# The experts' second product of a float32 kernel, computed as 2x2x2 blocks by seven products

**Profile.** How to read it: one execution, slowest core, us unless ns; L and a number is a source line. 1 busy time by engine, 2 the same in 40 slices (tenths; PEclk the granted TensorE clock), 3 DMA queues, 4 the chain that set the end, 5 groups by cost and what they waited for, 6 DMA issues and landing times.

```text
span 1380.4 us, 21390 instructions
## 1 busy us (share of the span) xinstructions
PE 1355.2 (98%) x7736; PEld 1254.4 (91%) x7736; DVE 860.8 (62%) x1375; ACT 705.6 (51%) x1378; POOL 423.0 (31%) x582
## 2 busy tenths in 40 slices
PE   7999999999999999999999999999999999999999
PEld 5888879999989898999999898989899999989897
DVE  5999985774647363867755554737677546455362
ACT  5999995653524252646634442425466435344241
POOL 3787874541122021215410221202144202122100
PEclk9999999999999999999999999999999999999999
DMA  4548631222153131322231542212222213121302
GB/s 100 140 132 182 171 88 65 77 87 82 56 132 96 55 90 33 108 77 76 84 99 30 125 106 77 69 54 91 79 77 83 87 31 108 45 80 59 92 9 84
DMA packets 190217, 117.84 MB, mean 85 GB/s; under 512 B 63872, under 2 KB 168352, under 8 KB 190112
## 3 DMA queue, kind: packets, MB, share of 16 engines
q1 hardware_dynamic: 187120, 111.41, 28.4%
q0 software_dynamic: 1792, 4.76, 2.1%
q10 hardware_dynamic: 1200, 0.30, 0.1%
HBM read 102.27 MB, written 14.16 MB: 84 GB/s over the span
## 4 chain that ended last, share of the span: by engine, by line
PE 95%; DVE 2%; ACT 1%; issue 1%; POOL 0%; DMA 0%; SPq 0%; ACTq 0%; DVEq 0%; POOLq 0%
PE pb L1068 28%; PE pb L1069 28%; PE pb L1070 28%; PE pt L479 3%; PE ov L505 3%; PE st L450 3%; PE ov L502 1%; DVE pzl L382 1%; PE st L465 1%; PE ov L521 1%; ACT pzh L302 1%; DVE xcl L682 0%; ACT probs L286 0%; DVE nmax L364 0%; DMA qn<-in_q_dram 0%
## 5 line engine op out<-in xcount | busy, mean ns | idle before, releaser
L1068 PE MATMUL pb<-xch,ul 128*128 128x384 f32 x1176 | 395.2, 336 | 4.5 <-DVE xcl L682 2.3
L1070 PE MATMUL pb<-xch,uh 128*128 128x384 f32 x1176 | 393.3, 334 | 0.0
L1069 PE MATMUL pb<-xcl,uh 128*128 128x384 f32 x1176 | 393.0, 334 | 0.0
L844 POOL TENSOR_TENSOR us<-ura 128x256 f32<-128x256 f32 x84 | 65.8, 783 | 838.0 <-DVE ul L777 822.2
L1068 PEld LDWEIGHTS pb<-xch,ul 128*128 128x128 f32 x1176 | 220.8, 188 | 9.9 <-issue 4.5
L1070 PE MATMUL pb<-ch,rh 128*128 128x512 f32 x576 | 224.6, 390 | 0.0
L1069 PE MATMUL pb<-cl,rh 128*128 128x512 f32 x576 | 224.5, 390 | 0.0
L1068 PE MATMUL pb<-ch,rl 128*128 128x512 f32 x576 | 224.0, 389 | 0.0
L1069 PEld LDWEIGHTS pb<-xcl,uh 128*128 128x128 f32 x1176 | 220.8, 188 | 0.9
L1070 PEld LDWEIGHTS pb<-xch,uh 128*128 128x128 f32 x1176 | 220.7, 188 | 0.0
L956 DVE TENSOR_TENSOR cl<-craw,ch 128x512 fp32r<-128x512 f32 x132 | 94.0, 724 | 107.8 <-ACT ch L891 107.4
(11 more groups left out here) (126 smaller groups left out, 2296.6 us busy)
## 6 DMA issues: line engine op xcount, KB each, us to landing
ura<-in_moe_w_dram SPq DMA_DIRECT2D x96, 256.0 KB, 3.1
craw<-in_moe_w_dram SPq DMA_DIRECT2D x96, 256.0 KB, 2.8
ura<-in_moe_w_gate_dram SPq DMA_DIRECT2D x36, 256.0 KB, 3.2
x1d<-halves SPq DMA_DIRECT2D x32, 288.0 KB, 2.7
ura<-in_moe_w_val_dram SPq DMA_DIRECT2D x36, 256.0 KB, 3.2
craw<-in_moe_w_out_dram SPq DMA_DIRECT2D x36, 256.0 KB, 2.9
out_dram<-mixed SPq DMA_DIRECT2D x18, 256.0 KB, 2.1
qn<-in_q_dram SPq DMA_DIRECT2D x32, 128.0 KB, 2.6
```

Source lines behind the costliest of these rows:

```text
L844: nc.gpsimd.tensor_tensor(us[:, 0, :], a21, a22, ALU.add).then_inc(us_ok, 1)
L1068: nc.tensor.matmul(acc, lhs[1], rhs[0], start=start, stop=False, skip_group_check=True)
L1069: nc.tensor.matmul(acc, lhs[0], rhs[1], start=False, stop=False, skip_group_check=True)
L1070: return nc.tensor.matmul(acc, lhs[0], rhs[0], start=False, stop=stop, skip_group_check=True)
```

**Timings so far.**

| what | value |
|---|---|
| time, median of 3 (lowest to highest) | 1380.47 us (1380.29 to 1382.31) |
| the profiled execution's time, its span | 1382.2 us, 1380.4 us |
| granted clock of TensorE, mean | 0.999 |
| PE (TensorE matmuls) busy | 1355.2 us, 98% of the span, 7736 matmuls |
| DVE (VectorE) busy | 860.8 us, 62% |
| ACT (ScalarE) busy | 705.6 us, 51% |
| POOL (GpSimd) busy | 423.0 us, 31% |
| chain that ended last | PE 95%, DVE 2%, ACT 1% |
| matmuls of the second product | 1728 of 128x512, 12 times 144 |

**Reference program.**

```python
def _moe_ref(x, w_gate, w_val, w_out):          # w_gate, w_val 512x1536, w_out 1536x512
    gate = 1.0 / (1.0 + np.exp(-(x @ w_gate)))
    val = x @ w_val
    return (gate * val @ w_out).astype(np.float32)
...
def _moe2_ref(x, domain_probs, w1, w2):         # w1 4x512x1024, w2 4x1024x512
    p = domain_probs / (domain_probs.sum(-1, keepdims=True) + 1e-09)
    out = np.zeros((N, D), dtype=np.float32)
    for e in range(E):
        h = np.maximum(x @ w1[e], 0.0)
        out += p[:, e:e + 1] * (h @ w2[e])
    return out.astype(np.float32)
```

**Change tried.** The second product of an expert is cut into two halves along tokens (384), along the hidden dimension (four unit pairs of 128 rows each) and along columns (256). Seven block products, each in two halves along the hidden dimension (`HALVES`), take the place of eight. The relu's result is kept as float32 in `rr`; sums of its blocks are made in place and in `cb`, and each half of a left operand is split into a ring of four (`ah`, `al`). The blocks of w2 are whole in SBUF, and their sums `t1` to `t4` are made on GpSimd, like most sums of the left operand. Product 1 is copied out of its banks before product 6 is added to them; likewise products 6 and 5. Results go to `mixed` by twelve VectorE steps of 256 columns, and for experts after the first nine copies are added by GpSimd. Loads of w2 are 512 KB blocks, and waits on the unit stage name the new buffers.

```diff
+HALVES = [(1, 0), (2, 0), (1, 1), (2, 1), (6, 0), (6, 1), (5, 0), (5, 1), (7, 0), (7, 1), (3, 0), (3, 1), (4, 0), (4, 1)]
+STEPS = len(HALVES)
+PIECES = OUTS + E * STEPS
+DONE = {1: 1, 2: 2, 6: 3, 5: 4, 7: 5, 3: 6, 4: 7}
+PRODUCTS = len(DONE)
+CHUNK, N2 = 3, DM // 2
+C11, C22, C12, C21 = 0, CHUNK, 2 * CHUNK, 3 * CHUNK
+MIXES = 4 * CHUNK
...
+        SUM_BANKS = {"a": (6, 7), "b": (2, 5), "c": (0, 1)}
+        SUM_OF = {1: "a", 6: "a", 7: "a", 4: "a", 2: "c", 5: "b", 3: "b"}
...
+        W_BLOCK = {"b11": craw[:, :, :].rearrange("p a (b n) -> p (a b) n", b=2), "b21": wraw[:, 0, :, :],
+                   "b12": wraw[:, 1, :, :], "b22": wraw[:, 2, :, :]}
+        W_T2 = s3b[:, 0:4 * N2].rearrange("p (g n) -> p g n", n=N2)
+        W_FROM = {1: W_BLOCK["b11"], 2: W_BLOCK["b21"], 6: W_T2, 5: W_BLOCK["b11"], 7: W_BLOCK["b12"],
+                  3: W_BLOCK["b22"], 4: W_BLOCK["b21"]}
+        def a_from(j, h):
+            if j == 6:
+                return cb[:, 2 * h:2 * h + 2, :]
+            return rr[:, 2 * h:2 * h + 2, {1: 0, 2: 3, 5: 1, 7: 0, 3: 3, 4: 2}[j], :]
+        def r_block(spot, h):
+            return rr[:, 2 * h:2 * h + 2, spot, :]
+        def first_piece(t):
+            s, e = divmod(t, E)
+            return PIECES * s + OUTS + STEPS * e
+        def last_unit(t):
+            s, e = divmod(t, E)
+            return UNITS * s + 2 * GUNITS + UUNITS * e + UUNITS - 1
...
+        def t2(pool, t):
+            pool.wait_ge(c11_ok, last_unit(t) + 1)
+            pool.wait_ge(c12_ok, last_unit(t) + 1)
+            pool.wait_ge(c22_ok, last_unit(t) + 1)
+            nc.gpsimd.tensor_tensor(W_T2, W_BLOCK["b22"], W_BLOCK["b11"], ALU.subtract).then_inc(t2_ok, 1)
+        def t4(pool, t):
+            pool.wait_ge(t2_ok, t + 1)
+            pool.wait_ge(c_lo, first_piece(t) + 4)
+            nc.gpsimd.tensor_tensor(W_BLOCK["b21"], W_BLOCK["b21"], W_T2, ALU.subtract).then_inc(t4_ok, 1)
+        def sum3(eng, t, h, ok):
+            eng.tensor_tensor(r_block(0, h), r_block(0, h), r_block(1, h), ALU.subtract).then_inc(ok, 1)
+        def sum1(eng, t, h, ok):
+            eng.tensor_tensor(r_block(1, h), r_block(1, h), r_block(2, h), ALU.add).then_inc(ok, 1)
+        def sum2(pool, t, h):
+            up = UUNITS * (t + 1)
+            if h == 0:
+                pool.wait_ge(rr_hi, up - 1)
+                pool.wait_ge(sums0_ok, 2 * t + 1)
+            else:
+                pool.wait_ge(sum3_ok, t + 1)
+            nc.gpsimd.tensor_tensor(cb[:, 2 * h:2 * h + 2, :], r_block(2, h), r_block(0, h), ALU.subtract)\
+                .then_inc(sum2_ok, 1)
+        def sum4(pool, t, h):
+            pool.wait_ge(a_lo, STEPS * t + (2, 4)[h])
+            pool.wait_ge(sum2_ok, 2 * t + h + 1)
+            nc.gpsimd.tensor_tensor(r_block(3, h), r_block(3, h), cb[:, 2 * h:2 * h + 2, :], ALU.subtract)\
+                .then_inc(sum4_ok, 1)
...
+        def add_copy(pool, t, i, copies, row, n, of, ok):
+            pool.wait_ge(copies, CHUNK * t + i + 1)
+            at = mixed[:, row + i, N2 * n:N2 * n + N2]
+            nc.gpsimd.tensor_tensor(at, at, o_copy(of, i), ALU.add).then_inc(ok, 1)
...
+        def pool_down(pool, t):
+            e = t % E
+            sum2(pool, t, 0)
+            t2(pool, t)
+            pool.wait_ge(a_lo, STEPS * t + 3)
+            sum3(nc.gpsimd, t, 1, sum3_ok)
+            sum2(pool, t, 1)
+            sum1(nc.gpsimd, t, 1, sum1_ok)
+            sum4(pool, t, 0)
+            t4(pool, t)
+            sum4(pool, t, 1)
+            if e:
+                for i in range(CHUNK):
+                    pool.wait_ge(mix_ok, MIXES * t + C11 + i + 1)
+                    add_copy(pool, t, i, o1_ok, 0, 0, 0, add1_ok)
+                for i in range(CHUNK):
+                    add_copy(pool, t, i, o6_ok, 0, 1, 1, add6_ok)
+                for i in range(CHUNK):
+                    add_copy(pool, t, i, o5_ok, CHUNK, 1, 0, add5_ok)
+        def w_hi(t, i):
+            j, h = HALVES[i]
+            c = first_piece(t) + i
+            if j in (1, 2):
+                act.wait_ge(w_in[("b11", "b21")[j - 1]], 16 * (t + 1))
+            if j == 3:
+                act.wait_ge(w_in["b22"], 16 * (t + 1))
+            if j in (6, 5, 7, 4):
+                act.wait_ge({6: t2_ok, 5: t1_ok, 7: t3_ok, 4: t4_ok}[j], t + 1)
+            act.wait_ge(c_used, c - CRING + 1)
+            nc.scalar.activation(ch[:, c % CRING, :], W_FROM[j][:, 2 * h:2 * h + 2, :].rearrange("p g n -> p (g n)"),
+                                 ACT.Copy).then_inc(c_hi, 1)
+        def w_lo(t, i):
+            j, h = HALVES[i]
+            c = first_piece(t) + i
+            dve.wait_ge(c_hi, c + 1)
+            nc.vector.tensor_tensor(cl[:, c % CRING, :], W_FROM[j][:, 2 * h:2 * h + 2, :].rearrange("p g n -> p (g n)"),
+                                    ch[:, c % CRING, :].bitcast(F32), ALU.subtract).then_inc(c_lo, 1)
+        def r_hi(t, i):
+            j, h = HALVES[i]
+            c = first_piece(t) + i
+            units = UUNITS * t + 2 * h + 2
+            if j in (1, 4):
+                act.wait_ge(rr_hi, units)
+            if j == 2:
+                act.wait_ge(r21_hi, units)
+            if j in (5, 7):
+                if h == 0:
+                    act.wait_ge(sums0_ok, 2 * t + 2)
+                else:
+                    act.wait_ge({5: sum1_ok, 7: sum3_ok}[j], t + 1)
+            if j in (6, 3):
+                act.wait_ge({6: sum2_ok, 3: sum4_ok}[j], 2 * t + h + 1)
+            act.wait_ge(c_used, c - CRING + 1)
+            nc.scalar.activation(ah[:, c % CRING, :, :], a_from(j, h), ACT.Copy).then_inc(a_hi, 1)
+        def r_lo(t, i):
+            j, h = HALVES[i]
+            c = first_piece(t) + i
+            dve.wait_ge(a_hi, STEPS * t + i + 1)
+            nc.vector.tensor_tensor(al[:, c % CRING, :, :], a_from(j, h), ah[:, c % CRING, :, :].bitcast(F32),
+                                    ALU.subtract).then_inc(a_lo, 1)
+        def copies(t, j, ok, row, n, of):
+            s, e = divmod(t, E)
+            for i in range(CHUNK):
+                if i < 2:
+                    act.wait_ge(dn_ps, PRODUCTS * t + DONE[j])
+                else:
+                    act.wait_ge(c_used, first_piece(t) + HALVES.index((j, 1)) + 1)
+                if e == 0:
+                    if s:
+                        act.wait_ge(out_dma, 16 * ROWS * s)
+                    to = mixed[:, row + i, N2 * n:N2 * n + N2]
+                else:
+                    if j == 5:
+                        act.wait_ge(add1_ok, CHUNK * adds_of(t) + i + 1)
+                    to = o_copy(of, i)
+                nc.scalar.activation(to, down_sum(SUM_OF[j], i), ACT.Copy, scale=share(t, row + i)).then_inc(ok, 1)
...
+                nc.vector.scalar_tensor_tensor(at, down_sum(SUM_OF[j], i), share(t, row + i), at, ALU.mult, ALU.add)\
+                    .then_inc(mix_ok, 1)
...
                 for e in range(E):
+                    t = E * s + e
                     for g in range(UUNITS):
                         act_unit(n0 + 2 * GUNITS + UUNITS * e + g)
+                        if g == 0:
+                            w_hi(t, 0)
+                        if g == 1:
+                            w_hi(t, 1)
+                            w_hi(t, 2)
+                        if g == 2:
+                            r_hi(t, 0)
+                            r_hi(t, 1)
+                            w_hi(t, 3)
+                    rest(last_unit(t))
+                    r_hi(t, 2)
+                    c21(last_unit(t))
+                    for i in range(4, STEPS):
+                        w_hi(t, i)
+                        if i == 4:
+                            r_hi(t, 3)
+                        r_hi(t, i)
+                        if i == 5:
+                            copies(t, 1, o1_ok, 0, 0, 0)
+                        if i == 8:
+                            copies(t, 6, o6_ok, 0, 1, 1)
+                        if i == 10:
+                            copies(t, 5, o5_ok, CHUNK, 1, 0)
+                        if i == 7:
                             second_hi(n0 + 2 * GUNITS + UUNITS * (e + 1) + 1)
                         if e == E - 1 and s + 1 < SUPERS:
+                            if i == 8:
                                 act.wait_ge(xb_in, 32 * (s + 1))
                                 act.wait_ge(pd[4], n0 + UNITS)
+                            if i in (8, 9):
+                                x_act_first(act, 2 * s + 2, i - 8)
+                            if i in (10, 11):
+                                x_act_b21(act, 2 * s + 2, i - 10)
+                                x_act_rest(act, 2 * s + 2, i - 10)
...
                 for e in range(E):
+                    t = E * s + e
                     for g in range(UUNITS):
+                        dve_unit(n0 + 2 * GUNITS + UUNITS * e + g)
+                        if g == 0:
+                            w_lo(t, 0)
+                        if g == 1:
+                            w_lo(t, 1)
```

(157 more changed lines are left out.)

149 lines of the change are left out of this document (68 added, 81 removed).

**Forecast.** The prediction took TensorE, busy 98% of the span, to bound the kernel. It summed 1380.5 - 29 (matmuls) + 26 (waits for product 1's copies) + 16 (next x) = 1393.5 us and said 1392 us, from 1362 to 1410.

**Effect.** New time over old: 1.1585, so slower.

The changed kernel takes 1599.94 us (median; 1599.49 to 1601.09) against 1381.31 us before in the same runs: a ratio of 1.1585, 95% interval 1.1572 to 1.1599. It is 218.6 us slower. The forecast was 1392 us, between 1362 and 1410.

A forecast was written before the change was run, and what follows sets the result against it.

The forecast's parts named there:

- The matmuls: Second product on TensorE: 252 matmuls of 256 columns replace 144 of 512, 2.4 us less, 12 times, 29 us off the path.
- GpSimd's sums at 2.1 and 2.8 us: Second product: sums in a row on GpSimd delay the copies of product 1; TensorE waits 2.2 us each time, 26 us.
- The next x on VectorE: Last expert of supers one and two: x work and added splits share VectorE, delaying halves 10 to 12; 8 us, twice: 16 us.
- VectorE's splits at 1.6 us for two: Last expert of supers one and two: each half needs two splits on VectorE, taken as about 1.6 us.
- the claim that mixing and tails hide: The two tail steps and the mixing were said to hide, with nothing added to the sum for them.
- the two terms of waiting: TensorE's waits for the copies of product 1, 26 us, and the delay from the next x on VectorE, 16 us.

**Why the prediction was wrong.**

The main cause of the measured outcome: VectorE's operations with two SBUF inputs are held up by each GpSimd operation that reads SBUF and runs beside them. The change put ten GpSimd sums of 2.2 to 3.1 us, and nine adds for most experts, beside some 28 splits on VectorE for which TensorE waits. With GpSimd occupied about as long and waited for in the same way, but by fills that read nothing, the kernel took 1439.3 us instead of 1599.9 us: 160.7 us less, nearly three quarters of the loss of 218.6 us. The split of 768 columns fell from 1549 ns to 993 ns (mean), that of product 6 from 2595 ns to 955 ns. The Trainium skill states this in "SBUF — State Buffer", section "Who interferes with whom": a VectorE instruction with two SBUF inputs contends with a GpSimd instruction that reads SBUF, not with one that only writes it, and the contention is an exclusive lock. The traces agree: beside the fills the split of product 6 kept 955 ns, and the sum of a PSUM and an SBUF operand kept 555 ns in the changed kernel.

The parts add up to what was measured, within 2 us: 1381.3 us before, 30 us less by the matmuls, 28 us more by the x work and about 8 us more in the stretches between second products (27.9 us before, 28.6 us) give the 1387.6 us with GpSimd's added operations small; 51.6 us for its chain and 160.7 us for the hold-ups give 1599.9 us.

Step by step:

- *The matmuls: 252 of 256 columns at 120 ns for 144 of 512 at 226 ns, 2.4 us less each time, 29 us.* Right. With GpSimd's added operations small, a second product without x work took 31.42 us against 33.95 us: 2.53 us less, 30.4 us for twelve.
- *GpSimd's sums at 2.1 and 2.8 us, in a row, so that TensorE waits 2.2 us each time for the copies of product 1: 26 us.* The mechanism is there and the size was short. The sums took 2.2 to 2.5 and 2.4 to 3.1 us. With the fills in place of the sums and adds, TensorE waited 1.87 us for the copies and 0.85 us before the half ahead of them, and a second product was 3.2 us longer than with small operations; in the experts with adds it was 4.7 us longer, with the same two waits and 1.5 us of matmuls at a lower clock behind them. In all this costs 51.6 us (1439.3 less 1387.6 us), twice the term.
- *The next x on VectorE: 8 us, twice.* The mechanism was right, the term mis-sized: 14.0 and 13.7 us, 28 us together, read as 45.4 and 45.2 us against 31.42 us for a fourth expert without x work, all with GpSimd's added operations small. TensorE's waits there are 8.8 us each time, near the 8 us; most of the rest is the matmuls behind them, which ran at a granted clock of 0.50 and took 4.3 us longer in the first of the two. With the x operations at 16 columns as well, the kernel took 18.1 us less.
- *What the sum left out.* This is the step that failed: it took VectorE's splits at 1.6 us for two, by what they take alone, while it placed GpSimd's sums on the same microseconds. In one second product after the change, pairs of them started 4.7 and 5.3 us apart. Every term that ran over VectorE, and the claim that mixing and tails hide, stood on that. In its place the runs show 160.7 us that no term of the sum held.

That the forecast favoured a slower kernel came from the two terms of waiting, which are real; the time itself it missed even without the hold-ups, as the kernel with fills took 1439.3 us.

The profile before had a hint that the prediction passed over. VectorE's groups in it, two of the same form and width:

```profile
L796 DVE TENSOR_TENSOR ul<-ura,uh 128x256 fp32r<-128x256 f32 x82 | 52.7, 643 | 7.3 <-ACT uh L763 6.0
...
L382 DVE TENSOR_TENSOR pal<-pt,pah 128x256 fp32r<-128x256 f32 x16 | 6.5, 403 | 0.0
```

The first has both inputs in SBUF and comes when GpSimd makes the next unit's weight sums; the second reads one operand from PSUM. The means alone (643 ns against 403 ns for as many columns) leave open whether PSUM is simply faster, but the timelines of the same kernel settle it:

```profile
621.50 0.74 POOL L844 TENSOR_TENSOR us<-ura 128x256 f32<-128x256 f32 x1 [5.65 <-DVE ul L777]
...
621.72 0.81 DVE L796 TENSOR_TENSOR ul<-ura,uh 128x256 fp32r<-128x256 f32 x1
...
628.94 0.43 DVE L796 TENSOR_TENSOR ul<-ura,uh 128x256 fp32r<-128x256 f32 x1
...
629.02 0.94 POOL L844 TENSOR_TENSOR us<-ura 128x256 f32<-128x256 f32 x1 [3.39 <-DVE ul L777]
```

Where the GpSimd sum started first, VectorE's subtraction took 0.81 us; where VectorE started first, it took 0.43 us, and the GpSimd sum 0.94 instead of 0.74 us. The 82 subtractions of this line divide without exception: 51 began while a GpSimd sum was running and took 0.57 to 1.01 us, the other 31 took 0.41 to 0.43 us. So the hold-up stood in the profile of the kernel before.

Nor could VectorE's slack take the load. The kernel before with only GpSimd's new subtractions, for which nothing waited, took 1427.0 us against 1381.3 us (ratio 1.033, 1.0309 to 1.0351): 46 us, and no wait of TensorE that is new in it ends with a GpSimd operation; they end with VectorE's. The sums carry most of the loss, the adds little: small adds with full sums gave 1568.3 us, full adds with small sums 1418.0 us, and both small 1387.6 us.

A second-order part is TensorE's clock. After the change its mean granted clock is 0.954, before 0.999. Windows of 2 us of the kernel after, in a fourth expert's second product (busy us of each engine, then the granted clock):

```profile
640.00:642.00 2.00, 0.00 (x0) 0.00 (x0) 2.00 (x2) 0.23 (x1) 1.24 (x1) 0.90 0.00 0
642.00:644.00 2.00, 1.85 (x8) 1.88 (x9) 2.00 (x6) 0.00 (x0) 1.47 (x2) 0.50 0.01 4
...
646.00:648.00 2.00, 1.97 (x17) 1.76 (x15) 2.00 (x3) 0.00 (x0) 2.00 (x2) 1.00 0.00 0
```

Behind the 2.86 us without a matmul up to 642.15 us TensorE runs at a granted clock of 0.50, the level of 1.2 instead of 2.4 GHz, and makes 8 matmuls in 2 us instead of 17. By the distances of starts (about 210 ns instead of 120 for 256 columns), 472 matmuls of the kernel after run at the lower pace and take 49 us longer than at the full one; with the fills they are 205 and 19 us, with the small operations 84 and 8 us. Part of those 49 us is hidden behind VectorE. So the 160.7 us may hold up to 30 us of clock (49 less 19), which is itself a consequence of the waits.

What stays open: how the 14 us of each x preparation divide between the width of its operations and their order in the queue beyond the 18.1 us above, why the clock fell behind the same waits in some experts and not in others, and whether another order of the same operations would keep the gain of the matmuls.

**What to carry to other kernels.**

Before GpSimd is given an elementwise operation, ask which VectorE operations with two SBUF inputs lie on the same microseconds, and price each of these at about the length of the GpSimd operation that it meets, not at its own. A busy share of 62% says nothing against it: VectorE works in order, and what is held up delays the short operation behind it that TensorE waits for. A group whose mean lies well over the same width elsewhere in the profile (643 against 403 ns here) is a sign to look for such a hold-up, and the single durations in the timeline, sorted by whether GpSimd was running at the start, decide it. If GpSimd must help, its fills held nothing up here, and neither was VectorE held up where it had one operand in PSUM (555 ns throughout).

**What the runs showed of the hardware that was not expected.**

- VectorE's duration in the profile holds the time it was held up: the same split of 768 columns was 945 ns at the shortest and 2972 ns at the longest, with no idle time shown before it. Means of groups hide this, minimum and median show it.
- The two engines took turns rather than sharing, and the one that started first was not slowed (0.43 us against 0.81 us for 256 columns in the kernel before). Beside GpSimd operations of 768 and 1024 columns, VectorE made about one operation for each of GpSimd's, 2.3 to 2.9 us long, whether it had 512 or 768 columns; beside adds of 256 columns the split of 768 took 1.48 us.
- GpSimd paid less, but it paid: the adds of 256 columns took 1212 ns on average in the changed kernel, and a sum of the same size took 0.73 us in a stretch in which VectorE was idle (at 596 us).
- GpSimd operations of only 4 to 16 columns still occupied it for 223 to 929 ns (means of their groups), so that shrinking them did not make them free.
